# x laid out by token tile with two weight units in it, combine weights turned in rounds 2 and 3, soft matrices read in runs of 16 and 8 KB

**Trace summary.** How to read it: one execution, slowest core, us unless ns; L and a number is a source line. 1 busy time by engine, 2 the same in 40 slices (tenths; PEclk the granted TensorE clock), 3 DMA queues, 4 the chain that set the end, 5 groups by cost and what they waited for, 6 DMA issues and landing times.

```text
span 370.0 us, 8979 instructions
## 1 busy us (share of the span) xinstructions
PE 325.7 (88%) x3264; PEld 232.7 (63%) x3265; DVE 176.1 (48%) x406; ACT 143.5 (39%) x329; POOL 101.2 (27%) x181
## 2 busy tenths in 40 slices
PE   0989979979988999968886799999999999999991
PEld 0667656657666763323224348888888888888880
DVE  2577768777786553281112869423231323223231
ACT  1466667676787332230110063233132232313131
POOL 5566656666676000000000000131121212122121
PEclk9999999999999999996998799999999999999997
DMA  7999999999999906899990740011101101010110
GB/s 303 352 425 410 414 422 417 414 422 419 418 390 394 397 34 228 283 398 397 402 338 2 275 182 3 28 57 57 57 28 57 57 28 57 28 57 28 57 58 32
DMA packets 23851, 81.64 MB, mean 221 GB/s; under 512 B 2312, under 2 KB 2312, under 8 KB 21776
## 3 DMA queue, kind: packets, MB, share of 16 engines
q1 hardware_dynamic: 20640, 73.08, 50.3%
q0 software_dynamic: 1920, 6.29, 4.5%
q10 hardware_dynamic: 1264, 1.92, 1.6%
HBM read 74.99 MB, written 6.29 MB: 220 GB/s over the span
## 4 chain that ended last, share of the span: by engine, by line
PE 60%; DMA 16%; DVE 8%; ACT 4%; POOL 4%; issue 3%; SPq 3%; DVEq 0%; ACTq 0%; POOLq 0%
PE ps L906 34%; DMA ring<-in_vt 11%; DMA ring<-in_moe_w 5%; PE ps L632 3%; POOL ring L505 3%; PE ps L645 3%; PE ps L892 3%; PE ps L602 3%; ACT work L973 2%; SPq L285 2%; PE ps L789 2%; PE ps L748 2%; DVE ps L1158 2%; PE ps L653 2%; PE ps L711 1%
## 5 line engine op out<-in xcount | busy, mean ns | idle before, releaser
L906 PE MATMUL ps<-high_w2b,hid_high 128*128 (+1 forms) x184 | 71.7, 390 | 0.0
L906 PE MATMUL ps<-low_w2b,hid_high 128*128 (+1 forms) x184 | 71.7, 390 | 0.0
L906 PE MATMUL ps<-high_w2b,hid_low 128*128 (+1 forms) x184 | 71.6, 389 | 0.0
L973 ACT ACTIVATE work<-ps,small 128x120 f32<-128x120 f32 x192 | 53.8, 367 | 39.4 <-DVE small L1162 39.3
L558 POOL DMA_INDIRECT out_x<-work,small x24 | 23.6, 982 | 142.0 <-DVE small L1395 86.9
L1402 DVE SCALAR_TENSOR_TENSOR hid_low<-ps,hid_high 128x1024 fp32r<-128x1024 f32 x26 | 31.8, 1224 | 56.6 <-ACT hid_high L1073 56.5
L1055 ACT ACTIVATE work<-ps,small 128x512 f32<-128x512 f32 x24 | 16.5, 689 | 94.0 <-PE ps L906 87.3
L602 PE MATMUL ps<-ident,work 128*120 128x128 f32 x192 | 32.2, 292 | 10.3 <-ACT work L973 10.2
L906 PEld LDWEIGHTS ps<-high_w2b,hid_low 128*128 128x128 f32 x184 | 34.5, 188 | 7.2
L906 PEld LDWEIGHTS ps<-high_w2b,hid_high 128*128 128x128 f32 x184 | 34.6, 188 | 6.9
L906 PEld LDWEIGHTS ps<-low_w2b,hid_high 128*128 128x128 f32 x184 | 34.6, 188 | 6.8
(11 more groups left out here) (230 smaller groups left out, 369.0 us busy)
## 6 DMA issues: line engine op xcount, KB each, us to landing
ring<-in_moe_w SPq DMA_DIRECT2D x13, 2048.0 KB, 13.3
ring<-in_qk SPq DMA_DIRECT2D x16, 1104.0 KB, 14.6
ring<-in_v SPq DMA_DIRECT2D x16, 780.0 KB, 10.2
ring<-in_moe_w SPq DMA_DIRECT2D x10, 512.0 KB, 11.3
ring<-in_vt SPq DMA_DIRECT2D x7, 384.0 KB, 9.1
comb<-in_vt SPq DMA_DIRECT2D x7, 384.0 KB, 8.3
x_or_g<-in_moe_w SPq DMA_DIRECT2D x1, 2048.0 KB, 8.8
whole_w2b<-in_moe_w SPq DMA_DIRECT2D x4, 512.0 KB, 9.3
```

The lines of the kernel that those rows point to most:

```text
L906: last = pe.matmul(ps[:, 4 + u, :], hidden_part[:, u, m * P:(m + 1) * P], matrix[:, bass.ds(e * UNIT + m * DM, DM)], start=m == 0 and i == ...
L973: last = act.activation(probs[u][:, j, :], sc[u][:, j // 2, (j % 2) * KC:(j % 2 + 1) * KC], ACT.Exp, bias=negmax[u][:, j:j + 1], scale=flo ...
```

**Timings so far.**

| | before |
|---|---|
| median of 3 runs | 371.97 us |
| the profiled execution | 371.7 us |
| its span in the profile | 370.0 us |
| TensorE busy (matmul) | 325.7 us, 88% |
| VectorE, ScalarE, GpSimd busy | 176.1, 143.5, 101.2 us |
| granted TensorE clock, mean of the span | 0.975 of full speed |
| DMA traffic | 81.64 MB, 23,851 packets, of them 21,776 from 2 to under 8 KB |
| a unit of soft weights into the ring, from issue to landing | 13.3 us, median of 13 |

**Task.**

```python
# attention over B=4, H=8, S=768, D=64 gives x of 3072 x 512
logits = x @ phi                                  # 3072 x 32
d = softmax(logits, axis=0)                       # dispatch weights
slot_input = (d.T @ x).reshape(8, 4, 512)
for e in range(8):
    h = np.maximum(slot_input[e] @ w1[e], 0.0)
    slot_out[e] = h @ w2[e]
x = softmax(logits, axis=1) @ slot_out            # combine weights
# then: top-1 of 8 experts by cosine logits over tau, gate_w * (relu(x @ w1b[e]) @ w2b[e])
```

**Change tried.** x is laid out by token tile and then by batch, and the slot inputs take the tiles in the order 1, 2, 3, 4, 5, 0. A new semaphore `si_part` counts after tile 3 and after tile 5; each count lets one weight unit (8 and 9) be loaded over tiles of x that are finished with. All later units take slots two places, not one, behind. The soft weights are loaded so that each partition reads one run of 16 KB (w1) or two of 8 KB (w2) where it read runs of 4 and 2 KB; the rows within a partition are then neighbours, so the transposed operand is taken with every fourth column (`every_fourth`). Unit 9 lies where the combine weights are put, so `comb_T`, `embeddings_T` and `combine_T` move to rounds 2 and 3, and VectorE computes the combine weights ahead of the first turned hidden rows.

```diff
...
@@ -98,7 +98,8 @@
         vT = [carve(S), comb[:, :, :].rearrange("p q s -> p (q s)")]
         qT = [t[:, 0:S] for t in qkT]
         kT = [t[:, S:S + KP] for t in qkT]
-        extra_unit = x_or_g[:, NQ * P:NQ * P + UNIT]
+        extra_unit = [x_or_g[:, NQ * P:NQ * P + UNIT], x_or_g[:, 2 * UNIT:3 * UNIT]]
+        TILE_ORDER = (1, 2, 3, 4, 5, 0)
 
         def xT_of(c):
 
...
@@ -112,7 +113,7 @@
         negmax = [small[:, 4 * u:4 * u + 4] for u in range(2)]
         rinv = [small[:, 16 + 4 * u:20 + 4 * u] for u in range(2)]
         kmax = [small[:, 24 + NB * u:24 + NB * u + NB] for u in range(2)]
-        x_sb = x_or_g[:, :].rearrange("p (b t d) -> p b t d", b=B, t=TT)
+        x_sb = x_or_g[:, :].rearrange("p (t b d) -> p b t d", b=B, t=TT)
 
 
         vb = [small[:, 1416 + SLAB * u:1416 + SLAB * (u + 1)] for u in range(2)]
...
@@ -257,9 +258,9 @@
 
         def unit_of(kidx):
 
-            if kidx == RING:
-                return extra_unit
-            s = kidx if kidx < RING else kidx - RING - 1
+            if RING <= kidx < RING + 2:
+                return extra_unit[kidx - RING]
+            s = kidx if kidx < RING else kidx - RING - 2
             return ring[:, s * UNIT:(s + 1) * UNIT]
 
         def as_w1(kidx):
...
@@ -275,15 +276,20 @@
 
         def load_unit(eng, kidx):
             t, e = units[kidx]
-            eng.dma_start(unit_of(kidx).rearrange("p (c n) -> p c n", n=t.shape[2]),
-                          t[e].rearrange("(c p) n -> p c n", p=P)).then_inc(unit_loaded[kidx], 16)
+            halves = 1 if t is w1 else 2
+            eng.dma_start(unit_of(kidx).rearrange("p (f r) -> p f r", f=halves),
+                          t[e].rearrange("(f p c) n -> p f (c n)", f=halves, p=P)).then_inc(unit_loaded[kidx], 16)
+
+        def every_fourth(rows, c):
+
+            return rows.rearrange("p (q c) -> p c q", c=DC)[:, c, :]
 
         def load_last(eng, half, u):
             t, e = units[2 * E - 2 + u]
             parts = unit_of(2 * E - 2 + u).rearrange("p (f m n) -> p f m n", f=2, n=t.shape[2])
             for f in range(2):
                 eng.dma_start(parts[:, f, 2 * half:2 * half + 2, :],
-                              t[e].rearrange("(f m p) n -> p f m n", f=2, p=P)[:, f, 2 * half:2 * half + 2, :])\
+                              t[e].rearrange("(f p m) n -> p f m n", f=2, p=P)[:, f, 2 * half:2 * half + 2, :])\
                     .then_inc(last_half[half][u], 16)
 
         def ahead(do, b, n, per_batch, last_batch):
...
@@ -318,7 +324,7 @@
 
         def ct_turn(n):
 
-            return n // 2
+            return 2 + n // 4
 
         def each_item(eng, body, head=None, last_apart=False):
 
...
@@ -390,10 +396,10 @@
                     sp.wait_ge(scores_done, B * NSTEP)
                 elif kidx == 7:
                     sp.wait_ge(logits_part, DC)
-                elif kidx == RING:
-                    sp.wait_ge(si_done, 1)
+                elif kidx < RING + 2:
+                    sp.wait_ge(si_part, kidx - RING + 1)
                 else:
-                    p = kidx - RING - 1
+                    p = kidx - RING - 2
                     if p % 4 < 2:
                         sp.wait_ge(h_done, p // 4 + 1)
                     else:
...
@@ -698,19 +704,21 @@
             pe.wait_ge(colmax_ready, 1)
             pe.matmul(ps[:, 7, 0:1], colmax4, ones[0:1, 0:1], start=True, stop=True).then_inc(colmax_done, 1)
 
-            for t in range(TT):
-                if t == 0:
+            for n, t in enumerate(TILE_ORDER):
+                if n == 0:
                     pe.wait_ge(disp_ready_a, 1)
                 elif t == TT // 2:
                     pe.wait_ge(disp_ready_d, 1)
-                elif t == TT - 1:
+                elif n == TT - 1:
                     pe.wait_ge(zpart_ready, 1)
                     pe.matmul(ps[:, 6, 256:257], sel4[:, :, :].rearrange("p b s -> p (b s)"), zpart,
                               start=True, stop=True).then_inc(z_done, 1)
                 for b in range(B):
                     last = pe.matmul(ps[b * SLOTS:(b + 1) * SLOTS, 0, :], disp[:, t, b * SLOTS:(b + 1) * SLOTS],
-                                     x_sb[:, b, t, :], start=t == 0, stop=t == TT - 1,
+                                     x_sb[:, b, t, :], start=n == 0, stop=n == TT - 1,
                                      tile_position=(0, b * SLOTS))
+                if t in (TT // 2, TT - 1):
+                    last.then_inc(si_part, 1)
             last.then_inc(si_done, 1)
 
             pe.wait_ge(l_ready, 1)
...
@@ -721,16 +729,16 @@
 
             pe.wait_ge(selr_ready, 1)
             for c in range(DC):
-                if c % 2 == 0:
-                    pe.wait_ge(si_ready, c // 2 + 1)
-                last = pe.matmul(ps[:, 1, c * SLOTS:(c + 1) * SLOTS], si_sb[:, c * P:(c + 1) * P], selr,
+                if c == 0:
+                    pe.wait_ge(si_ready, 2)
+                last = pe.matmul(ps[:, 1, c * SLOTS:(c + 1) * SLOTS], every_fourth(si_sb, c), selr,
                                  start=True, stop=True)
             last.then_inc(siT_done, 1)
 
             def comb_T():
                 pe.wait_ge(comb_ready, 1)
                 for t in range(TT):
-                    to = ps[:, 5, t * P:(t + 1) * P] if t < 4 else ps[:, 2, (t - 4) * P:(t - 3) * P]
+                    to = ps[:, 5, t * P:(t + 1) * P] if t < 4 else ps[:, 3, (t - 4) * P:(t - 3) * P]
                     last = pe.transpose(to, comb[:, t * B:(t + 1) * B, :].rearrange("p b s -> p (b s)"), ident[:, :])
                 last.then_inc(combT_done, 1)
 
...
@@ -770,13 +778,21 @@
             for pr in range(E // 2):
                 if pr == 0:
                     soft_up(1)
+                if pr == 2:
+                    comb_T()
+                    embeddings_T()
+                elif pr == 3:
+                    combine_T(4)
+                    pe.wait_ge(combT_ready, 1)
                 pe.wait_ge(h_ready, pr + 1)
-                if pr == 2:
-                    pe.wait_ge(combT_ready, 1)
                 for m in range(4):
-                    last = pe.transpose(ps[:, 2 + pr % 2, m * P:(m + 1) * P], h_sb[pr % 2][:, m * P:(m + 1) * P],
+                    last = pe.transpose(ps[:, 2 + pr % 2, m * P:(m + 1) * P], every_fourth(h_sb[pr % 2], m),
                                         ident[:, :])
                 last.then_inc(hT_done, 1)
+                if pr == 2:
+                    combine_T(0)
+                elif pr == 3:
+                    combine_T(5)
                 pe.wait_ge(hT_ready, pr + 1)
                 if pr < E // 2 - 1:
                     pe.wait_ge(unit_loaded[4 * pr + 2], 16)
...
@@ -791,12 +807,8 @@
                                          start=pr == 0 and m == 0, stop=pr == E // 2 - 1 and m == 3,
                                          tile_position=(0, j * SLOTS))
                 last.then_inc(so_done, 1)
-                if pr == 0:
-                    comb_T()
-                for n in range(NCT):
-                    if ct_turn(n) == pr:
-                        if n == 1:
-                            embeddings_T()
+                if pr == 2:
+                    for n in range(1, 4):
                         combine_T(n)
                 if 1 <= pr < E // 2 - 1:
                     soft_up(pr + 1)
...
@@ -1019,12 +1031,13 @@
                 if pr == 1:
                     act.wait_ge(emb_squares, 1)
                     act.activation(enorm[:, 1:2], enorm[:, 0:1], ACT.Sqrt).then_inc(emb_norms, 1)
+                if pr == 2:
                     act.wait_ge(combT_done, 1)
                     act.activation(combT[:, 0:BANK], ps[:, 5, :], ACT.Copy).then_inc(act_seq, 1)
-                    act.activation(combT[:, BANK:S], ps[:, 2, 0:S - BANK], ACT.Copy).then_inc(combT_ready, 1)
+                    act.activation(combT[:, BANK:S], ps[:, 3, 0:S - BANK], ACT.Copy).then_inc(combT_ready, 1)
                     act.wait_ge(act_seq, 1)
                 for n in range(0, NQ // 4, 2):
-                    if max(ct_turn(n), 1) == pr:
+                    if ct_turn(n) == pr:
                         act.wait_ge(cT_done, n + 1)
                         act.activation(cT[:, n * 4 * P:(n + 1) * 4 * P], ps[:, 7, :], ACT.Copy).then_inc(cT_ready_a, 1)
             act.wait_ge(so_done, E // 2)
...
@@ -1264,7 +1277,6 @@
                     dve.wait_ge(so_done, pr - 1)
                 dve.tensor_copy(hT[pr % 2].rearrange("p m c -> p (m c)"), ps[:, 2 + pr % 2, :]).then_inc(hT_ready, 1)
 
-            turn_hidden(0)
             dve.wait_ge(cexp_done, 1)
             link(dve.tensor_reduce(rsum, comb[:, :, :], X, ALU.add))
             link(dve.tensor_scalar(rsum, rsum, 1e-9, None, ALU.add))
...
@@ -1275,6 +1287,7 @@
             dve.wait_ge(comb_ready, 1)
             link(dve.tensor_copy(c_high[:, :, :], comb[:, :, :]))
             dve.tensor_copy(c_parts[:, :, 0, :], c_high[:, :, :])
+            turn_hidden(0)
```

(8 more changed lines are left out.)

**Forecast.** Soft weight transfers set the end; once they land at about 186 us, TensorE is nearly as late, ending about 189.5, 7.7 us before 197.2. 371.97 - 7.7 gives about 364.2 us, between 361.5 and 368.

**After the run.** Faster: a run takes 1.1% less time than it did.

| | before | changed |
|---|---|---|
| median | 371.97 us | 367.38 us (367.02 to 371.71) |
| ratio to before | | 0.9889, 95% interval 0.9857 to 0.9922 |
| the profiled execution, its span | 371.7, 370.0 us | 368.98, 367.3 us |
| mean granted clock in it | 0.975 | 0.980 |
| packets | 23,851 | 15,147 |

By the ratio the change saves 4.1 us, 1.1%. The profiled execution of the changed kernel is 1.6 us above its median, so it shows where time goes, not how much is typical.

What follows compares the result with a forecast made beforehand.

Steps and rivals of the forecast that it cites:

- The transfers of the soft weights set the end: End of the soft mixture: waits run over DMA until 195.09 us, then only over the last 16 matmuls.
- The idle stretch goes, 5 us gained: DMA engines, 0.44 busy at 145 to 150 us: earlier requests let transfers run from about 145 us, 5 us gained.
- The strided operands and the single wait cost perhaps 0.4 us: TensorE's operands with every fourth column and one wait for both halves of the slot inputs: perhaps 0.4 us lost.
- Longer runs, 2 us: Soft weight loads: longer runs may raise 400 GB/s to 418, so eight units take 40 us, 2 us less.
- They then land at about 186 us: Soft weight transfers: the last eight units, requested earlier and moved faster, have landed at about 186 us.
- TensorE at 189.5 us: Soft mixture: after first expansions at 157.4 us, 22 us of matmuls plus 10 us of other work end about 189.5.
- The clock as the way to the other side: TensorE's groups after 157 us: all slow gives 378 us, one or two 366 to 369; slower by over 0.3%, chance 0.03.
- Half a microsecond in attention: Attention's last loads, ahead of the soft mixture, may gain half a microsecond.

Runs made afterwards that it cites:

- its second measurement: The changed kernel measured again with no edit, against the kernel before: 368.83 us median, ratio 0.990.

**Why the direction was right and the gain half of what was forecast.**

The forecast was 364.2 us (between 361.5 and 368), 7.7 us saved; 367.38 us were measured, 4.1 us saved (ratio 0.9889). The main cause of what was saved: two weight units of 2 MB are queued behind unit 7, so that the DMA engines work through the slot inputs and the first expansion, and the last transfer that TensorE waits for releases it at 190.9 us, not 195.1. With the second of them requested after the first expansion, as before, the ratio went back to 0.998; with both requested only after the slot inputs it stayed at 0.9924. A part is not theirs: with neither the second unit nor an early request, the long runs, the new order of x and the later turn of the combine weights alone gave 0.9954.

The main cause of what was missing: the first expansion, which frees the next buffer, came 2.3 us later than before, through weight loads with every fourth column and, in both profiles, a stretch at half clock. With the reordering moved out of those loads the kernel took 0.9823 and 0.9852 of the time before, 5.5 to 6.6 us saved.

- **"The transfers of the soft weights set the end": right.** In both kernels the chain of waits runs over a weight transfer into the last 16 matmuls.
- **"The idle stretch goes, 5 us gained": right about the stretch, too large in sum.** At 145 to 150 us the rate rose from 125 to 316 GB/s. But the forecast let transfers run without a break from 145 us. The two early units were done at 156 us, the next could be requested only when the first expansion was complete, and this came at 156.29 us, not 154.00: the rate was 270 GB/s from 155 to 160 us. With both requests 3.8 us later the kernel loses only 0.9 to 1.3 us, so most of the early start was lost in this hole. 1.7 us of the lateness are the half clock; where that was absent in a profile of a kernel that is the same up to its last two units, the hole was 344 GB/s.
- **"The strided operands and the single wait cost perhaps 0.4 us": the term that was mis-sized.** From the end of the slot inputs to the first expansion it took 3.3 us where it took 2.0. Eight weight loads that take every fourth column last 329 ns each, contiguous ones 192. They stand ahead of the request for the next unit. With ScalarE's copies doing the reordering, at the same 381 ns a copy, the kernel took 366.2 us (ratio 0.9823; 0.9852 when repeated), with the slot inputs' copy alone 0.9838. That is about 2 us for 1.3 us of loads and waiting. Why it is more is not shown; a likely reason is the half clock in the first expansions, which both profiles of the changed kernel have and none of the five with the copies doing the reordering. It is not bound to the loads, though: five other profiles with the every-fourth loads are without it, too. The Trainium skill, SBUF — State Buffer, section "Door 1: The DMA port swizzle", says that accesses that move to a new 16-byte line pay a penalty; by that the trace agrees for TensorE's loads, every fourth float32 being a new line each time (329 against 192 ns). The same section of the Trainium skill counts a step of 4 float32 as free; these loads show that it is not.
- **"Longer runs, 2 us": the rate was right, the gain was hidden.** 423 to 439 GB/s inside a stretch of transfers, where the kernel before moves 397 from 157 to 190 us. The Trainium skill, DMA: Bandwidth & Descriptors, section "Where 436 GB/s comes from", puts the ceiling at 435; the trace is near it, with 432 from 160 to 175 us, though one stretch of 5 us in it shows 439. Yet long runs alone gave 0.6 us, with an interval that includes none, and taking them out of the changed kernel cost 0.9 us or, against its second measurement, 0.5. They brought their own price, the every-fourth operand; with that paid by ScalarE, the kernel is 2.3 to 3.4 us faster than with the old runs (0.9823 and 0.9852 against 0.9914).
- **"They then land at about 186 us": the step that failed.** The last one released TensorE at 190.9 us. The forecast divided bytes by rate from the first request on, and that sum does not give the kernel before either: 148.3 + 42 is 190.3 us, and TensorE was released there at 195.1. Counted from 195.1 the 5 and 2 us would have given 188. Part of the shortfall is the last landing, which comes about 2 us after the rate has fallen (33 GB/s at 189 us; 72 at 193 us in the kernel before), part the hole, and part the 354 GB/s from 180 to 185 us, for which the short last transfers are likely and not shown to be the reason.
- **"TensorE at 189.5 us": its sum was right, its start was not.** The forecast let TensorE end its six groups at 189.5 us, 32 us after the first expansions end at 157.4. Without the wait for the last transfer they would have ended at 191.4 us (187.56 + 1.92 + 1.92), 31.8 us after the first expansions, but these ended at 159.6. So even with transfers in time the soft mixture would have ended 5.8 us earlier than before, not 7.7; with the wait of 1.5 us it was 4.2.
- **The clock as the way to the other side: it happened in part.** In the profile of the changed kernel TensorE's clock stood at half from 151.3 to 154.7 us, and the first two expansions took 8.77 us, not 7.07. It fell again at about 195.7 us, after 1.5 us of waiting and a stretch of small matmuls, and the routed logits (the 12 small matmuls that give the routed mixture its scores) took 2.78 us, not 1.63. In all 1.5 us came back behind the soft mixture: from the end of its last matmul to the end of the span it is 174.3 us, before 172.8. The kernel before had a group at half clock too (6.03 us), but beside the transfers, which went on at 401 and 409 GB/s behind it. The changed kernel's times follow its clock: 367.0 to 367.4 us at a mean of 0.985, 369.0 at 0.980, 371.7 at 0.968. The profiled execution is the one of 369.0 us. By an estimate, 3.4 us at half clock lower the mean over 367 us by 0.005, which is all that parts it from the three fastest; whether those had the half clock in the first expansions no profile shows, but the second execution that was profiled, near the median of its set (368.55 against 368.83 us), had it.
- **"Half a microsecond in attention": not shown.** The slot inputs began at 141.8 us in the changed kernel and at 142.55 in one that differs only behind that point.

With the reordering in ScalarE's copies and the last two units split three to one the kernel takes 364.67 us (ratio 0.9776, interval 0.9743 to 0.9809), the fastest version run here, and about what was forecast for the change.

**What to carry to other kernels.**

When transfers set the end, ask how much is queued when the next buffer comes free, not only when the first request goes out: the second unit in the queue was worth 3.0 to 3.4 us, and a start of both 3.8 us earlier 0.9 to 1.3. Before trusting a sum of bytes over rate, see whether it gives the landing of the kernel before; here it was 4.8 us short. A layout that lengthens the transfers' runs has to be undone somewhere; put the reordering into a copy out of PSUM that is there anyway, not into the operand that TensorE loads, above all not ahead of the instruction that frees the next buffer. And once transfers are no longer late, look at what stands behind the last one: with the last two units split three to one, so that 8 matmuls stood behind the last transfer in place of 16, the last 32 ran without a wait between them, and the kernel took 364.67 us where it had taken 367.55 and 366.16.

**What the runs showed of the hardware that was not expected.**

- A 128x128 float32 weight load of TensorE from SBUF with every fourth column takes 329 ns, a contiguous one 192 ns (transposition of the slot inputs). In the transposition of the hidden rows, whose loads have the same shape, the two are 212 and 140 ns; why these are shorter is open. ScalarE's copies with every fourth column of PSUM as input take what contiguous ones take (381 and 383 ns for 128x256, 688 and 689 ns for 128x512).
- Sixteen such loads in the hidden rows' transpositions cost nothing that can be measured (0.9838 with them, 0.9823 and 0.9852 without).
- Weight units in runs of 16 and 8 KB move at 423 to 439 GB/s (432 over the 15 us from 160 to 175), in runs of 4 and 2 KB at 385 to 412 (401 over the 20 us from 160 to 180).
- With three idle matmuls more on TensorE, the mean clock of six executions lay at 0.986 to 0.992; without them it was 0.972 to 0.981 in the same set and 0.980 to 0.983 in another.
- The last transfer releases TensorE about 2 us after the data rate has fallen: at 190.9 us with 33 GB/s at 189 to 190, at 195.1 us with 72 GB/s at 193 to 194 in the kernel before.
